# Residuals of the probabilities per PSUM bank; q and k of a head split as one tile, with the score operands assembled by SBUF transfers

### Which function is being tuned?

```python
def _attn_ref(q, k, v, proj):
    scale = 1.0 / np.sqrt(D)
    q_bits = (np.einsum('bhsd,dk->bhsk', q, proj) > 0).astype(np.int64)
    k_bits = (np.einsum('bhsd,dk->bhsk', k, proj) > 0).astype(np.int64)
    mask = q_bucket[:, :, :, None] == k_bucket[:, :, None, :]   # buckets: bits as binary numbers
    scores = scale * np.matmul(q, k.transpose(0, 1, 3, 2))
    scores = np.where(mask, scores, -1000000000.0)
    scores = scores - np.max(scores, axis=-1, keepdims=True)
    attn = np.exp(scores)
    attn = attn / (np.sum(attn, axis=-1, keepdims=True) + 1e-09)
    return np.matmul(attn, v)

def reference(...):
    x = attention output, heads side by side      # 1536 x 512
    x = (s * relu(x @ w_in) ** 2 + b) @ w_out
    return top-1 mixture of experts of x
```

### What does the change do?

- `probs_lo`: one VectorE subtraction over both banks (768 elements a partition) becomes two of 384, each released by its own bank's `pt_hi`, and each with a semaphore of its own; the transposes into bank 4 wait for the first alone, those into bank 5 for the second.
- q and k of a head lie in one tile, k in the lower 64 partitions and q in the upper. One rounding and one subtraction split both. Three SBUF transfers per head copy the q parts to where the scores want them, and a fourth copies the rounded k over the remainder of q after the hash. q and k are loaded from HBM once instead of twice.
- The hash takes 6 products instead of 8, and it and the bits are done one tile earlier (t = 0 instead of t = 1). The transfers of the bits come before the loads of weights in the sync engine's queue.

```diff
--- before.py
+++ after.py
@@ -126,19 +126,18 @@
         bits_sb = put("bits_sb", [P, HALF])
         assert cursor[0] <= shared + WREG
         cursor[0] = shared + WREG
-        q_raw = put("q_raw", [P, 2, S])
-        k_raw = put("k_raw", [P, 2, S])
+        kq_raw = put("kq_raw", [P, 2, S])
+        hash_sb = put("hash_sb", [P, 2, P])
+        hash_hi = put("hash_hi", [P, 2, P], f32r)
+        hash_lo = put("hash_lo", [P, 2, P], f32r)
         split_at = cursor[0]
-        q1 = put("q1", [P, 2, S], f32r)
-        q2 = put("q2", [P, 2, S], f32r)
-        k1 = put("k1", [P, 2, S], f32r)
-        k2 = put("k2", [P, 2, S], f32r)
+        kq_hi = put("kq_hi", [P, 2, S], f32r)
+        kq_lo = put("kq_lo", [P, 2, S], f32r)
+        q_split = put("q_split", [P, 2, S], f32r)
+        q_bits = put("q_bits", [P, 2, S], f32r)
         v_nat = put("v_nat", [P, 2, NT, D])
         v_split = put("v_split", [P, 2, NT, P], f32r)
         pt_lo = put("pt_lo", [P, 2, NT, HALF], f32r)
-        hash_hi = put("hash_hi", [P, 4, P], f32r)
-        hash_lo = put("hash_lo", [P, 2, P], f32r)
-        hash_sb = put("hash_sb", [P, 4, P])
         neg_max = put("neg_max", [P, 2])
         row_scale = put("row_scale", [P, 2])
         row_bias = put("row_bias", [P, 2])
...
@@ -360,9 +357,8 @@
         def _(sp):
             def load_qk(h):
                 j = h % 2
-                for half in (slice(0, D), slice(D, P)):
-                    sp.dma_start(q_raw[half, j, :], q[h, :, :]).then_inc(qk_loaded[j], 16)
-                    sp.dma_start(k_raw[half, j, :], keys[h, :, :]).then_inc(qk_loaded[j], 16)
+                sp.dma_start(kq_raw[0:D, j, :], keys[h, :, :]).then_inc(qk_loaded[j], 16)
+                sp.dma_start(kq_raw[D:P, j, :], q[h, :, :]).then_inc(qk_loaded[j], 16)
 
             def load_v(h):
                 sp.dma_start(v_nat[:, h % 2, :, :].rearrange("p t d -> p (t d)"), v[h, :, :])\
@@ -377,20 +373,27 @@
             def load_w_out(n):
                 sp.dma_start(w_out_raw[:, n * DM:(n + 1) * DM], w_out_v[:, n, :]).then_inc(w_out_loaded, 16)
 
+            def copy_q(h):
+
+                j = h % 2
+                sp.wait_ge(qk_split[j], h // 2 + 1)
+                for to, of in ((q_split[0:D, j, :], kq_hi[D:P, j, :]), (q_bits[0:D, j, :], kq_hi[D:P, j, :]),
+                               (q_split[D:P, j, :], kq_lo[D:P, j, :])):
+                    sp.dma_start(to.bitcast(f32), of.bitcast(f32)).then_inc(q_copied[j], 16)
+
             def place_bits(h):
+
                 j = h % 2
                 sp.wait_ge(bits_done, h + 1)
+                sp.wait_ge(q_copied[j], 48 * (h // 2) + 48)
                 for c in range(2 if h > 0 else 1):
                     cols = slice(c * HALF, (c + 1) * HALF)
-                    sp.dma_start(q2[D:D + 2 * NB, j, cols].bitcast(f32), bits_sb[32 * c:32 * c + 2 * NB, :])\
+                    sp.dma_start(q_bits[D:D + 2 * NB, j, cols].bitcast(f32), bits_sb[32 * c:32 * c + 2 * NB, :])\
                         .then_inc(bits_placed[j], 16)
-                    sp.dma_start(k2[D:D + 2 * NB, j, cols].bitcast(f32), bits_sb[64 + 32 * c:64 + 32 * c + 2 * NB, :])\
+                    a = 64 + 32 * c
+                    sp.dma_start(kq_hi[D:D + 2 * NB, j, cols].bitcast(f32), bits_sb[a:a + 2 * NB, :])\
                         .then_inc(bits_placed[j], 16)
-
-            def copy_q(h):
-                j = h % 2
-                sp.wait_ge(q_rounded[j], h // 2 + 1)
-                sp.dma_start(q2[0:D, j, :].bitcast(f32), q1[0:D, j, :].bitcast(f32)).then_inc(q_copied[j], 16)
+                sp.dma_start(kq_lo[D:P, j, :].bitcast(f32), kq_hi[0:D, j, :].bitcast(f32)).then_inc(bits_placed[j], 16)
 
             def store_pair(i):
                 sp.wait_ge(result_done, 4 * i + 4)
@@ -406,8 +409,7 @@
                                          x_pairs[KD * b + kd, :, (first - b * NT) * P:(end - b * NT) * P])\
                                 .then_inc(x_loaded, 16)
 
-            sp.dma_start(q_raw[0:D, 0, :], q[0, :, :]).then_inc(qk_loaded[0], 16)
-            sp.dma_start(q_raw[D:P, 0, :], q[0, :, :]).then_inc(qk_loaded[0], 16)
+            sp.dma_start(kq_raw[D:P, 0, :], q[0, :, :]).then_inc(qk_loaded[0], 16)
             sp.dma_start(proj_sb[D:P, :], proj[:, :]).then_inc(small_loaded, 16)
             load_qk(1)
             load_v(0)
@@ -429,14 +431,13 @@
                     load_qk(2)
                 if h + 1 < NH:
                     copy_q(h + 1)
+                if h + 3 < NH:
+                    load_qk(h + 3)
+                if h + 1 < NH:
+                    place_bits(h + 1)
                 if h + 1 < NH:
                     load_w_in(h + 1)
                 load_w_out(h)
-                if h + 3 < NH:
-                    sp.wait_ge(qk_split[(h + 1) % 2], (h + 1) // 2 + 1)
-                    load_qk(h + 3)
-                if h + 1 < NH:
-                    place_bits(h + 1)
                 if h + 2 < NH:
                     sp.wait_ge(v_ready, h + 1)
                     load_v(h + 2)
@@ -502,19 +503,14 @@
             def qk(h):
 
                 j = h % 2
-                pool.wait_ge(qk_loaded[j], 64 * (h // 2) + 64)
+                pool.wait_ge(qk_loaded[j], 32 * (h // 2) + 32)
                 if h >= 2:
 
                     pool.wait_ge(scores_ready, NT * (h - 2) + NT)
-                nc.gpsimd.tensor_copy(q1[:, j, :], q_raw[:, j, :]).then_inc(q_rounded[j], 1)
-                nc.gpsimd.tensor_copy(k1[:, j, :], k_raw[:, j, :]).then_inc(k_rounded[j], 1)
-                pool.wait_ge(k_rounded[j], h // 2 + 1)
-                nc.gpsimd.tensor_tensor(k2[:, j, :], k_raw[:, j, :], k1[:, j, :].bitcast(f32), ALU.subtract)\
-                    .then_inc(k_split, 1)
-                pool.wait_ge(k_split, h)
-                nc.gpsimd.tensor_tensor(q1[D:P, j, :], q_raw[D:P, j, :], q1[D:P, j, :].bitcast(f32), ALU.subtract)\
+                nc.gpsimd.tensor_copy(kq_hi[:, j, :], kq_raw[:, j, :]).then_inc(qk_rounded[j], 1)
+                pool.wait_ge(qk_rounded[j], h // 2 + 1)
+                nc.gpsimd.tensor_tensor(kq_lo[:, j, :], kq_raw[:, j, :], kq_hi[:, j, :].bitcast(f32), ALU.subtract)\
                     .then_inc(qk_split[j], 1)
-                pool.wait_ge(qk_split[j], h // 2 + 1)
 
             def v_parts(h):
 
@@ -644,7 +640,7 @@
                 dve.wait_ge(dve_step, done[0])
 
             nc.vector.memset(hash_sb[:, :, :], 0.0)
-            nc.vector.memset(q2[:, :, :].bitcast(f32), 0.0)
+            nc.vector.memset(q_bits[:, :, :].bitcast(f32), 0.0)
             nc.vector.memset(factor[0:D, :], -MASK)
             nc.vector.memset(factor[D:P, :], 1.0)
             chain(nc.vector.memset(bound[:, :], 0.0))
@@ -657,24 +653,20 @@
                 nc.vector.memset(bound[32 * c:32 * c + NB, :], 0.0)
             dve.wait_ge(small_loaded, 32)
             for c in range(2):
-                a = 32 * c
-                nc.vector.tensor_copy(hash_sb[:, c, a:a + NB], proj_sb[:, :])
-                nc.vector.tensor_scalar(hash_sb[:, c, a + NB:a + 2 * NB], proj_sb[:, :], -1.0, None, ALU.mult)
-                a = 64 + 32 * c
-                nc.vector.tensor_scalar(hash_sb[:, 2 + c, a:a + NB], proj_sb[:, :], -1.0, None, ALU.mult)
-                last = nc.vector.tensor_copy(hash_sb[:, 2 + c, a + NB:a + 2 * NB], proj_sb[:, :])
+                a, b = 32 * c, 64 + 32 * c
+                nc.vector.tensor_copy(hash_sb[D:P, c, a:a + NB], proj_sb[D:P, :])
+                nc.vector.tensor_scalar(hash_sb[D:P, c, a + NB:a + 2 * NB], proj_sb[D:P, :], -1.0, None, ALU.mult)
+                nc.vector.tensor_scalar(hash_sb[0:D, c, b:b + NB], proj_sb[0:D, :], -1.0, None, ALU.mult)
+                last = nc.vector.tensor_copy(hash_sb[0:D, c, b + NB:b + 2 * NB], proj_sb[0:D, :])
             chain(last)
             chain(nc.vector.tensor_copy(hash_hi[:, :, :], hash_sb[:, :, :]))
-            nc.vector.tensor_tensor(hash_lo[:, :, :], hash_sb[:, 0:2, :], hash_hi[:, 0:2, :].bitcast(f32), ALU.subtract)
-            nc.vector.tensor_tensor(hash_hi[D:P, 2:4, :], hash_sb[D:P, 2:4, :], hash_hi[D:P, 2:4, :].bitcast(f32),
-                                    ALU.subtract).then_inc(hash_ready, 1)
-
-            dve.wait_ge(qk_loaded[0], 64)
-            nc.vector.tensor_copy(q1[:, 0, :], q_raw[:, 0, :]).then_inc(q_rounded[0], 1)
-            dve.wait_ge(q_rounded[0], 1)
-            nc.vector.tensor_tensor(q1[D:P, 0, :], q_raw[D:P, 0, :], q1[D:P, 0, :].bitcast(f32), ALU.subtract)
-            dve.wait_ge(k_rounded[0], 1)
-            nc.vector.tensor_tensor(k2[:, 0, :], k_raw[:, 0, :], k1[:, 0, :].bitcast(f32), ALU.subtract)\
+            nc.vector.tensor_tensor(hash_lo[:, :, :], hash_sb[:, :, :], hash_hi[:, :, :].bitcast(f32), ALU.subtract)\
+                .then_inc(hash_ready, 1)
+
+            dve.wait_ge(qk_loaded[0], 32)
+            nc.vector.tensor_copy(kq_hi[:, 0, :], kq_raw[:, 0, :]).then_inc(qk_rounded[0], 1)
+            dve.wait_ge(qk_rounded[0], 1)
```

(57 more changed lines are left out.)

### What does the profiler show before the change?

One profiled execution on the slowest core, in us unless ns is written; L12 is line 12 of the kernel. 1 busy time (PEld: TensorE's weight loads), 2 busy tenths in 40 slices (PEclk: granted clock), 3 DMA queues, 4 the chain that ended last, 5 costly groups with the idle time before them and its releaser, 6 DMA issues.

```text
span 803.2 us, 12057 instructions
## 1 busy us (share of the span) xinstructions
PE 730.7 (91%) x3900; PEld 628.5 (78%) x3901; DVE 450.8 (56%) x853; ACT 331.9 (41%) x632; POOL 177.5 (22%) x204
## 2 busy tenths in 40 slices
PE   1799999999999989999999999999938989999994
PEld 1788888888888877888888888888726778888883
DVE  4788888888888855545443344333474582222221
ACT  1577677777777753333222222222223361111110
POOL 5454455544555200000000000000011221112111
PEclk9999999999999999999999999999967999999998
DMA  5744343543433201000300001000136450111110
GB/s 125 169 113 119 95 121 90 161 126 98 120 90 107 77 34 53 0 1 1 105 1 1 1 0 53 1 1 0 53 112 242 162 218 26 39 39 39 42 50 25
DMA packets 36491, 58.42 MB, mean 73 GB/s; under 512 B 5727, under 2 KB 17759, under 8 KB 36448
## 3 DMA queue, kind: packets, MB, share of 16 engines
q1 hardware_dynamic: 33760, 50.08, 21.3%
q0 software_dynamic: 2400, 7.34, 2.7%
q10 hardware_dynamic: 288, 0.43, 0.2%
HBM read 44.08 MB, written 9.96 MB: 67 GB/s over the span
## 4 chain that ended last, share of the span: by engine, by line
PE 78%; DVE 13%; ACT 3%; issue 3%; DMA 1%; ACTq 0%; POOL 0%; DVEq 0%; POOLq 0%
PE ps L1184 52%; PE ps L1229 6%; DVE pt_lo L706 5%; PE ps L1243 4%; DVE neg_max L692 4%; PE ps L1200 3%; PE ps L1257 3%; PE ps L1217 2%; PE ps L1218 2%; ACT pt_hi L1021 2%; PE ps L1450 1%; PE ps L1364 1%; PE ps L1426 1%; DVE row_bias L698 1%; PE ps L1353 1%
## 5 line engine op out<-in xcount | busy, mean ns | idle before, releaser
L1184 PE MATMUL ps<-x_parts,w_in_hi 128*128 128x512 f32 x384 | 118.4, 390 | 0.0
L768 DVE TENSOR_TENSOR g_sb<-g_sb 128x512 f32<-128x512 f32 x48 | 33.2, 692 | 142.1 <-ACT g_sb L1067 142.1
L1021 ACT ACTIVATE pt_hi<-ps 128x384 fp32r<-128x384 f32 x192 | 83.9, 489 | 61.0 <-PE ps L1229 59.0
L1009 ACT ACTIVATE probs<-ps,row_bias,row_scale 128x768 f32<-128x768 f32 x96 | 95.5, 995 | 26.6 <-DVE row_bias L698 26.1
L692 DVE TENSOR_REDUCE neg_max<-ps 128x1 f32<-128x768 f32 x96 | 91.0, 948 | 24.2 <-PE ps L1218 24.0
L706 DVE TENSOR_TENSOR pt_lo<-ps,pt_hi 128x768 fp32r<-128x768 f32 x96 | 91.4, 952 | 12.7 <-ACT pt_hi L1021 11.9
L1229 PE MATMUL ps<-ident,probs 128*128 128x128 f32 x576 | 80.5, 277 | 18.4 <-DVE pt_lo L706 17.9
L1229 PEld LDWEIGHTS ps<-ident,probs 128*128 128x128 f32 x576 | 65.5, 141 | 34.1 <-issue 20.6
L1067 ACT ACTIVATE g_sb<-ps 128x512 f32<-128x512 f32 x48 | 28.7, 598 | 151.3 <-PE ps L1184 151.3
L1184 PEld LDWEIGHTS ps<-x_parts,w_in_hi 128*128 128x128 f32 x384 | 72.1, 188 | 14.9
L1184 PE MATMUL ps<-w_sb,xe_hi 128*128 (+1 forms) x224 | 74.4, 414 | 5.5 <-DVE xe_lo L941 2.8
(11 more groups left out here) (178 smaller groups left out, 1269.4 us busy)
## 6 DMA issues: line engine op xcount, KB each, us to landing
w_raw<-in_moe_w SPq DMA_DIRECT2D x12, 1024.0 KB, 7.8
q_raw<-in_q SPq DMA_DIRECT2D x32, 192.0 KB, 3.8
k_raw<-in_k SPq DMA_DIRECT2D x30, 192.0 KB, 4.1
w_in_raw<-in_moe_w_in SPq DMA_DIRECT2D x16, 256.0 KB, 3.3
w_out_raw<-in_moe_w_out SPq DMA_DIRECT2D x16, 256.0 KB, 3.6
v_nat<-in_v SPq DMA_DIRECT2D x16, 192.0 KB, 2.6
q<-q SPq DMA_DIRECT2D x16, 192.0 KB, 2.9
x_pairs<-x_pair SPq DMA_DIRECT2D x8, 384.0 KB, 2.5
```

What stands on the lines that cost most here:

```text
L768: nc.vector.tensor_tensor(g_sb[:, m, :], g_sb[:, m, :], g_sb[:, m, :], ALU.mult).then_inc(g_step, 1)
L1009: nc.scalar.activation(probs[:, m, :].rearrange("p (c n) -> p c n", c=2), banks(2 * m, 2), ACT.Exp, bias=row_bias[:, m:m + 1], scale=row_s ...
L1021: nc.scalar.activation(pt_hi[:, c, a * HT:(a + 1) * HT, x * P:(x + 1) * P], ps[:, 4 + a, 0:HALF].rearrange("p (k n) -> p k n", n=P), ACT.C ...
L1184: ins = nc.tensor.matmul(out, stationary[a], moving[b], start=first and (a, b) == passes[0], stop=last and (a, b) == passes[-1])
```

### How long did it take before?

| what | before |
|---|---|
| median of 3 runs | 804.42 us (804.38 to 805.92) |
| the profiled execution | 805.09 us, span 803.2 us |
| PE busy | 730.7 us, 91% of the span |
| DVE busy | 450.8 us, 56% |
| ACT busy | 331.9 us, 41% |
| GpSimd (POOL) busy | 177.5 us, 22% |
| attention stage | about 20 to 298 us |
| PE / DVE / ACT busy from 125 to 150 us | 23.20 / 21.47 / 17.98 us of 25 |
| granted TensorE clock in the attention stage | 1.00 |
| q<-q transfer inside SBUF, 192 KB, issue to landing | 2.9 us |
| scores of the first tile begin | 19.86 us |
| tiles in the attention stage | 16 heads x 6 = 96 |

### What was expected?

The prediction took VectorE to bound the attention stage once its loop with PE vanished. Savings of 15 us there and 1.5 us at the start gave 804.4 - 16.5 = 788 us, range 780 to 798.

### What happened to the run time?

New time over old: 0.9769, so faster.

The changed kernel takes 786.45 us (median of 4 runs, 784.76 to 787.67) against 804.68 us before: ratio 0.9769, 95% interval 0.9744 to 0.9794. The profiled execution has a span of 783.0 us against 803.2 us.

What follows compares the result with a forecast made beforehand.

Steps and rivals of the forecast that it cites:

- a loop of transposes, roundings and remainder: Attention stage: transposes wait for the previous tile's remainder, it for both roundings, they for transposes; about 2.6 us a tile.
- the two: Attention stage: PE and VectorE tied by transposes, roundings and remainder; 24 us of VectorE waits over 79 tiles.
- The price of the second instruction: VectorE's split subtraction: about 550 ns for 384 elements, 0.09 us overlap; adds 0.06 us a tile, 5 us over 79.
- The way to a slower kernel: At 669 ns per 384-element subtraction, 29 us added against 24 us of waits; with late transfers near 810 us; slower 0.09.
- Which engine bounds the stage afterwards: Attention stage: VectorE was to bound it once the loop with PE vanished.
- the main term: Attention stage: shorter VectorE waits from the remainder per bank save 15 us, two thirds of at most 23 us.
- a ceiling of 23 us: Attention stage: the most that can go over all 96 tiles; 24 - 5 = 19 us over 79.
- the discount: Attention stage: only two thirds of the possible gain counted, 15 us, since the two engines still meet unevenly.
- The shorter hash: Hash on PE: loses a quarter of 1.39 us, 0.35 us a head, lying inside waits already counted.
- The start: Before the first scores: less VectorE work but more transfers, 1.5 us less.
- The longer transfers: Transfers to the scores: four small ones, then a 192 KB copy; late by at most 0.5 us a head, 8 us in all.

### Why was the prediction right, and where it was not?

The prediction was 788 us, and the changed kernel takes 786.45 us.

**The main cause.** The gain comes from releasing the transposes bank by bank. Banks 4 and 5 exist once, so the transposes of a tile had to wait for the remainder of the tile before, over both banks. From 60 to 240 us PE waited 10.6 us for it in the kernel before, and not at all in the changed one. With the whole change the kernel takes 786.5 us. With the transposes waiting for both subtractions again it takes 802.9 us, 16.5 of the 18.2 us gained, and PE's wait is back, 14.1 us. With both subtractions held until both roundings are done, but the transposes released one by one, it takes 786.0 us: no loss. And the remainder per bank put alone into the kernel before gives 792.3 us, 12.6 us less.

**Which loop it was.** The limit was said to be a loop of transposes, roundings and remainder, 2.6 us a tile. That loop is real: it stands in the chain of waits before, about once a head, and again when the two subtractions are made one (2.5 us from remainder to remainder). But it is only part of the limit. A head took 16.81 us, 2.80 us a tile and not 2.6, and ScalarE's roundings hold only 5% of the chain of before from 90 to 125 us. With the early release taken out again they are gone from the chain, and the gain is gone all the same. What closes there is a longer way round: remainder, transposes, PE's products and scores, row maximum, next remainder, 5.44 us for two tiles or 2.72 us a tile. Both ways pass through the release of the transposes. So the place of the remedy was right, and the loop that the prediction named was only one of the two it opened.

**One of the two reasons was idle.** The prediction gave two: transposes start half a remainder earlier, and the first remainder needs one rounding instead of two. The first is all of it. VectorE still has a row maximum and its two small operations to do (0.95 + 0.15 + 0.21 us) while the roundings run, so a rounding that counts earlier mostly meets a busy engine: even with both roundings demanded, VectorE waited only 2.0 us before the subtractions from 60 to 280 us.

**The price of the second instruction** was put at 0.06 us a tile, from 550 ns for 384 elements less 0.09 us of overlap. The operation takes 548 ns, and two in a row occupy 1.01 us against 0.95: right. The way to a slower kernel, that each would take 669 ns like the operation on the bits, is out. It was also weighed unevenly: its 29 us were for 96 tiles, the 24 us of waits against them for 79; over 96 tiles the waits are 29 us too. By the Trainium skill ("VectorE: DVE Perf Modes", the section on the trn2 errata), a float32 addition of two tensors with N elements takes (N + 151) / 0.96 ns, checked there at 512 and 2048 elements. Carried over to this subtraction, which reads one operand from PSUM, that is an estimate of 557 ns for 384 and 957 for 768; the trace's 548 and 952 agree within 2%.

**Which engine bounds the stage afterwards** was wrong: not VectorE but PE, whose instructions fill the whole chain from 90 to 125 us, and which was busy for all of the 25 us from 150 us on, VectorE for 23.58. The busy times of before had it already: from 125 to 150 us PE was busy for 23.20 us and VectorE for 21.47.

**The size of the main term** was nearly right. It was put at 15 us, two thirds of a ceiling of 23 us, and the discount was a guess. Added to the rest of the change, the remainder per bank took 16.1 us off the attention stage; added to the kernel before, 11.2 us.

**The shorter hash was put at nothing**, as lying inside VectorE's waits, and this term was wrong. The hash stood in the chain of waits already before (1.39 us at 96.00 and at 112.81 us), so its length counted: all of the change but the remainder per bank took 5.2 us off the attention stage, and the hash's 0.34 us in each of 15 heads make 5.1 us. That the hash is what gave them rests on this sum; no run changed it alone.

So the sum came out near by some luck. The traces of the two kernels show 21.3 us gained in the attention stage, where 15 were counted, and 0.8 us lost at the start, where a gain of 1.5 was counted; the two errors pull in opposite directions.

**The start** was to gain 1.5 us by less VectorE work. It lost 0.8 us. Fewer loads were needed, and GpSimd's split of head 1 began at 6.86 us instead of 10.28 us and ran beside VectorE's work on head 0: a rounding of 768 elements took 2.15 us instead of 0.56. With GpSimd held back until VectorE was through, the first scores began at 18.16 us, 1.7 us before those of the old kernel, close to the 1.5 us forecast. So the saving was there, and what failed is that nothing was put down for what the earlier load sets off.

**The longer transfers** were the risk, put at up to 0.5 us a head. In the changed kernel they cost next to nothing, 1.3 us of PE's time from 25 to 285 us, but only because the hash moved by one tile. With the hash in its old place PE waited for the copy in every head, 28.4 us in all, and the kernel took 820.4 us, slower than before the change. The remainder per bank does not need that move, but the single tile for q and k does, and the prediction did not say so.

### What carries over to other kernels?

Where engines hand a buffer round that exists once, look for the release that comes last in the loop and make that finer, by bank; here a second instruction and semaphore cost 0.06 us a tile and gained 12.6 us alone, 14.4 us on top of the rest. Look for every loop that passes through that release, and not only for the shortest. A finer wait at another point of the same loop, with the release left coarse, gained nothing. When a load gets shorter, ask what begins earlier through it and whom it meets; and before a chain of transfers is lengthened, compare the time from its last producer to landing (6.1 us here) with the distance to the first reader, tile by tile.

### What did the runs show of the hardware?

VectorE and GpSimd hindered each other as if they took turns. VectorE's rounding began at 8.02 us, beside a GpSimd subtraction that ran from 7.91 to 9.76 us, and ended at 10.17 us, 0.41 us after it; alone it takes 0.55 us. By the Trainium skill ("SBUF — State Buffer", section "SBUF: two separate sides"), VectorE and GpSimd share a pair of ports, "not a bandwidth split" but a lock: a VectorE operation in a mode that uses two ports, or one with two inputs in SBUF beside a GpSimd operation that reads SBUF, or the GpSimd operation, whichever starts first, holds it for its whole instruction, and the other is blocked. These rows agree on the order; fully blocked until 9.76 us, the rounding would have ended 0.55 us later, and it ended after 0.41. GpSimd's subtraction did not suffer (1.85 us beside VectorE, 1.82 us without), but its next two operations did: a rounding took 0.83 us instead of 0.51, and a subtraction of 384 elements 1.59 us instead of 0.99. The remainders of the probabilities, which read one operand from PSUM, took 545 to 550 ns each from 100 to 200 us of the changed kernel, a stretch in which GpSimd was at work (7.27 of the 25 us from 150 us on).

To issue each of four transfers of 12 rows (18 KB each) took the sync engine's queue 0.71 to 0.81 us, longer than the 0.53 us for a 192 KB copy. Of the 6.1 us from the bits to the scores, 3.2 us passed in issuing these four, one after the other, and 2.83 us in the copy behind them.

With the hash in its old place, PE's granted clock fell to the lower level (1.2 GHz) three times between 30 and 310 us, after it had waited 2.45, 1.77 and 2.18 us for the copy and resumed. Products with 384 columns then followed each other every 0.32 us instead of 0.17. After the other twelve waits for the copy, of 1.72 to 2.10 us, it did not fall, and no run here shows what decides it.
